# GpSimd makes the low parts of the first stage's left factors, and the first unit's second weights are loaded and split behind the attention's inputs

## The chip, the cores and the metric

The kernel runs on one core of a Trainium2 chip. The metric is the device time of one execution in microseconds. Before the change three runs gave a median of 1994.24 us, from 1993.55 to 1995.27.

## The reference

Three parts follow each other, all in float32.

```python
kv  = einsum('bhsd,bhse->bhde', k, v)            # q, k, v: 4 x 8 x 576 x 64
o   = einsum('bhsd,bhde->bhse', q, kv)
o   = o / sqrt(mean(o*o, -1) + 1e-6) * g_norm
x   = o.transpose(0, 2, 1, 3).reshape(2304, 512)
h   = x @ w_in                                   # 512 x 2048
x   = (max(h, 0) + alpha * min(h, 0)) @ w_out    # 2048 x 512
P   = exp(x @ w_gate - max)                      # 2304 x 8, then 8 rounds that
                                                 # norm its rows and columns
out = sum over e of P[:, e] * (max(x @ w1[e], 0) @ w2[e])   # 8 experts, 512 x 1024 x 512
```

## The kernel before

**Attention.** It goes in 16 turns, one for each batch and pair of heads. A turn loads q, k and v of its pair (three DMAs of 288 KB each), turns q on TensorE (`turn_q`, L926), multiplies k by v (L941), spreads the result (L948), multiplies q by it (L958), and two to three turns later turns the normed result into x (`turn_x`, L972). There are four sets of input buffers, so the loads of turn n + 4 are issued by SyncE when k times v of turn n is done (L352). ScalarE takes q, kv, the squares, the root and x out; VectorE sums the squares (`square_sums`, L683), norms (`norm`, L696 and L700) and builds the block-diagonal kv (`take_kv`, L690). The order on each engine is the order of its code, and waits on semaphores tie the engines together.

**The two networks.** They run as 240 units over stages: a unit is a chunk of 256 hidden columns for a pair of 384-token blocks, and stage 0 is the first pair's eight units of the leaky network. The first product is made by a Strassen-Winograd scheme with seven products (M1, M2, M6, M5, M7, M3, M4, in that order; L1050 to L1053). Each product needs a left factor (A11, A12, S2, S1, S3, S4, A22, in the same order) and a sum of weights. To keep float32 accuracy every operand is split into a high part (rounded to fp32r) and a low part (the rest), and each product is hi x hi + hi x lo + lo x hi. The second product (L1078 to L1080) of unit u - 1 stands between the products of unit u.

**Who makes what for unit 0.** GpSimd takes the differences of the first weights (`differences`, L432 to L437), splits them (L463, L466, L445, L449), splits the second weights of unit 0 (L470, L456), and, once the first half of x is there, makes the sums S1 to S4 of stage 0 (L476 to L482). Then follow, for each later unit, `differences(u)`, `first_low(u)` and `second_low(u - 1)`. ScalarE makes the high parts of the left factors in turns 11 to 15 (`factor_high`, L531, by the table `FIRST_SPLITS`). VectorE makes the low parts (`factor_low`, L726): A11 in turn 13, A12 and S2 in turn 14, S1 in turn 15 (the table `FIRST_LOWS`), and S3, S4 and A22 inside unit 0's step. The product i of stage 0 waits for its low part (`xc_lo`). In unit 0's step on ScalarE, `sums_high(1)` (L564) waits for GpSimd's `differences(1)`, and behind it stand `below_zero(0)` and the high part of C12 (L579); the first product of unit 1 waits for VectorE's low part of C12.

**Loads of weights.** SyncE's stream `load_weights(u)` issues two DMAs of 256 KB for the first weights (L368) and two for the second (L373). `load_weights(0)` stands behind the q, k, v of turn 5, ahead of those of turn 6; `load_weights(1)` and then `load_weights(2)` stand behind the q, k, v of turn 15. From unit 2 on the first weights wait for `b_lo` of the unit before the last, the second for `w2_lo`.

Of the kernel before, what the change touches and what calls it, by code (L numbers as in the profile page):

```python
# [6 lines left out]
F32 = mybir.dt.float32  # L7
F32R = mybir.dt.float32r
ALU = mybir.AluOpType
# [3 lines left out]
P = 128  # L13
# [4 lines left out]
FSET = 1024  # L18
MLP_SETS = 2
# [22 lines left out]
HALF_F = CHUNKS * P  # L42
# [21 lines left out]
def moe_program(nc, q, k, v, g_norm, w_in, w_out, alpha, w_gate, w1, w2, out):  # L64
    ctx = ExitStack()
    with ctx:
# [152 lines left out]
        def unit(u):  # L219

            if u < MLP_UNITS:
                return u // (MLP_SETS * CHUNKS), u // CHUNKS % MLP_SETS, u % CHUNKS
            e = u - MLP_UNITS
            return e // (EXPERTS * CHUNKS), MLP_SETS + e // CHUNKS % EXPERTS, e % CHUNKS
# [23 lines left out]
        def whole(s, i):  # L248

            return place(s, i, x, ring)  # L250

        def high(s, i):
            return slot(ring_parts, s, HIGH_AT[i])

        def low(s, i):

            return place(s, i, x_parts, ring_parts)
# [6 lines left out]


        FIRST_SPLITS = {11: (A11,), 12: (A12,), 13: (S2, S1), 14: (S3, S4), 15: (A22,)}
        FIRST_LOWS = {13: (A11,), 14: (A12, S2), 15: (S1,)}

        def before_last(u):

# [76 lines left out]
        @block.sync  # L347
        def _(sp):
            def load_qkv(b, i):
                for j, src in enumerate((q, k, v)):  # L350
                    view = src[b, 2 * i:2 * i + 2].rearrange("h (p t) d -> p h (t d)", t=TG)
                    sp.dma_start(qkv[i][j].rearrange("p h t d -> p h (t d)"), view)\  # L352
                        .then_inc(kv_in[i] if j else q_in[i], 16)

            def load_weights(u):
                _, s, c = unit(u)
                f = c * P
                if s < MLP_SETS:
                    first = [w_in[:, s * FSET + f + o:s * FSET + f + o + P] for o in (HALF_F, 0)]
                    second = [w_out[s * FSET + f + o:s * FSET + f + o + P, :] for o in (0, HALF_F)]  # L360
                else:
                    e = s - MLP_SETS
                    first = [w1[e, :, f + o:f + o + P] for o in (HALF_F, 0)]
                    second = [w2[e, f + o:f + o + P, :] for o in (0, HALF_F)]
                if u >= 2:
                    sp.wait_ge(b_lo, u - 1)
                for i in range(2):
                    sp.dma_start(raw1[:, u % 2, KT * i:KT * (i + 1), :], first[i].rearrange("(k p) c -> p k c", p=P))\  # L368
                        .then_inc(raw1_in[u % 2], 16)
                if u >= 2:  # L370
                    sp.wait_ge(w2_lo, u - 1)
                for i in range(2):
                    sp.dma_start(raw2[:, u % 2, i, :], second[i]).then_inc(raw2_in[u % 2], 16)  # L373

            for i in range(HEAD_PAIRS):
                load_qkv(0, i)
            for b in range(1, BATCH):
                for i in range(HEAD_PAIRS):
                    sp.wait_ge(kv_done, HEAD_PAIRS * (b - 1) + i + 1)
                    load_qkv(b, i)  # L380
                    if (b, i) == (1, 1):
                        load_weights(0)
            load_weights(1)

            def store(p):
                for t in range(TILES):
                    sp.wait_ge(y_taken, TILES * (sums_before(MLP_UNITS + EXPERTS * CHUNKS * (p + 1)) - 1) + t + 1)
                    for at, n in pieces(p, t):
                        b, tg, r = at // SEQ, at % SEQ // ROWS, at % ROWS
                        rows = out.rearrange("(b p t) d -> b t p d", b=BATCH, t=TG)[b, tg, r:r + n, :]  # L390
                        o = at - (TILES * p + t) * P
                        sp.dma_start(rows, acc[o:o + n, t, :]).then_inc(out_done, 16)

            for u in range(2, UNITS):
                load_weights(u)
                p, s, c = unit(u)
                if p and s == MLP_SETS and c == 2:
                    store(p - 1)
            store(PAIRS - 1)
            sp.wait_ge(out_done, 16 * stores_before(PAIRS, 0))  # L400
# [3 lines left out]
        def _(pool):  # L404
# [49 lines left out]
            def second_low(u):  # L454
                pool.wait_ge(w2_hi, u + 1)
                nc.gpsimd.tensor_tensor(w2l[:, u % 2].rearrange("p i d -> p (i d)"),  # L456
                                        raw2[:, u % 2].rearrange("p i d -> p (i d)"),
                                        w2h[:, u % 2].rearrange("p i d -> p (i d)").bitcast(F32),
                                        ALU.subtract).then_inc(w2_lo, 1)
# [6 lines left out]
            nc.gpsimd.tensor_copy(w1h[:, 0, T1:, :].rearrange("p m c -> p (m c)"),  # L466
                                  tt[:, :, :].rearrange("p m c -> p (m c)")).then_inc(t_hi, 1)
            first_low(0)
            pool.wait_ge(raw2_in[0], 32)
            nc.gpsimd.tensor_copy(w2h[:, 0].rearrange("p i d -> p (i d)"),  # L470
                                  raw2[:, 0].rearrange("p i d -> p (i d)")).then_inc(w2_hi, 1)
            second_low(0)

            a11, a12, a21, a22 = blocks(x, 0)
            pool.wait_ge(x_ready, 2 * (TURNS // 2))
# [4 lines left out]
            nc.gpsimd.tensor_tensor(whole(0, S3), a11, a21, ALU.subtract).then_inc(xsum, 1)  # L480
            pool.wait_ge(xsum, 3)
            nc.gpsimd.tensor_tensor(whole(0, S4), a12, whole(0, S2), ALU.subtract).then_inc(xsum, 1)  # L482

            for u in range(1, UNITS):
                differences(u)
# [194 lines left out]
        def _(dve):  # L680
# [42 lines left out]
            def factor_low(s, i):  # L723
                dve.wait_ge(xsum, 4 * s + 4)
                dve.wait_ge(xc_hi, PRODUCTS * s + i + 1)
                nc.vector.tensor_tensor(low(s, i), whole(s, i), high(s, i).bitcast(F32),  # L726
                                        ALU.subtract).then_inc(xc_lo, 1)
# [110 lines left out]
            def step(u):  # L838
                made = before_last(u) if u < UNITS else None
                if u < UNITS:  # L840
                    s = stage_of(u) + 1
                    if u == 0:
                        square_sums(TAIL_X + 1)
                    side_sum(u, C11, M2, m1s[:, :], 1)
                    side_split(u, C11)
                    if u == 0:
                        factor_low(0, S3)
                        norm(TAIL_X + 1)
                        factor_low(0, S4)
                        square_sums(TAIL_X + 2)  # L850
                        factor_low(0, A22)
                if u == GATE_UNIT + 1:
                    dve.wait_ge(exp_ready, 1)
                    rows(0)
# [44 lines left out]
            for n in range(TURNS):  # L899
                if n >= 2:  # L900
                    square_sums(n - 2)
                    norm(n - 2)
                take_kv(n)
                if n == 3:
                    dve.wait_ge(alpha_ready, 1)
                    nc.vector.tensor_scalar(betaT[:, :], alphaT[:, :], -1.0, 1.0, ALU.mult, ALU.add)\
                        .then_inc(beta_ready, 1)
                for i in FIRST_LOWS.get(n, ()):
                    factor_low(0, i)
            dve.wait_ge(beta_ready, 1)  # L910
            for u in range(UNITS + 1):
                step(u)
# [237 lines left out]
```

## Time and profile before

| | us |
|---|---|
| median of the three runs | 1994.24 |
| profiled execution, its own time | 1995.62 |
| its span | 1993.8 |
| TensorE matmul busy | 1973.4 (99%) |
| VectorE busy | 798.4 (40%) |
| ScalarE busy | 810.3 (41%) |
| GpSimd busy | 1149.3 (58%) |
| mean granted clock of TensorE | 0.997 |

The profiled execution took 1.82 us more than its span, for what lies ahead of the first and behind the last record. The shares of busy time are means over the whole span; the attention and the first two units are its first 93 us, and only there do engines other than TensorE and the DMAs decide. In the profile, PE is TensorE's matmuls, PEld its weight loads, DVE is VectorE, ACT ScalarE, POOL GpSimd, SP SyncE, whose DMA issues are marked SPq. L12 is line 12 of the kernel before.

### The profile page before, as it was taken

Reading aid. Unit: us, or ns where it says so; the run is one execution under the profiler, and the core shown is the slowest. Engines: PE = TensorE matmul, PEld = TensorE weight load, DVE = VectorE, ACT = ScalarE, POOL = GpSimd, SP = SyncE. Lnnn points to the kernel's source line nnn. Section 1 sums busy time; section 2 is a strip of 40 time slices with the busy share of each in tenths; the row PEclk is TensorE's granted clock in tenths of the full one; section 3 lists DMA queues with packets and bytes.
Section 4 is the critical chain, followed back from the end, with each engine's and each line's share of the span. In section 5 each row is a group of like instructions: output and inputs, shape, how many; then the busy total and the mean of one; then the engine's idle time right before and its main releaser. Section 6 shows DMA issues by size and latency. Waiting matters only on the chain.

```text
span 1993.8 us, 26242 instructions
## 1 busy us (share of the span) xinstructions
PE 1973.4 (99%) x10396; PEld 1774.9 (89%) x10396; DVE 798.4 (40%) x1386; ACT 810.3 (41%) x1400; POOL 1149.3 (58%) x860
## 2 busy tenths in 40 slices
PE   8899999999999999999999999999999999999999
PEld 7888988988888898888888888988888888888888
DVE  4755556554454332334323333233432333323333
ACT  5644444444433333434434333344343343333432
POOL 2366466465556666556665566655666655666553
PEclk9999999999999999999999999999999999999999
DMA  9422222222222222222232222222223222222221
GB/s 253 108 64 64 64 64 64 64 64 64 64 64 64 64 65 77 71 64 64 64 107 74 64 64 63 69 80 64 64 64 96 81 68 64 64 64 75 74 64 43
DMA packets 174985, 146.44 MB, mean 73 GB/s; under 512 B 9728, under 2 KB 141840, under 8 KB 174864
## 3 DMA queue, kind: packets, MB, share of 16 engines
q1 hardware_dynamic: 174144, 144.74, 24.7%
q8 instruction: 83, 1.36, 0.3%
q14 instruction: 38, 0.31, 0.1%
q10 hardware_dynamic: 720, 0.03, 0.0%
HBM read 140.01 MB, written 4.72 MB: 73 GB/s over the span
## 4 chain that ended last, share of the span: by engine, by line
PE 96%; DVE 1%; DMA 1%; SPq 0%; issue 0%; ACT 0%; DVEq 0%
PE ps L1080 17%; PE ps L1079 17%; PE ps L1078 16%; PE ps L1052 15%; PE ps L1050 14%; PE ps L1053 14%; DMA qkv<-in_v 1%; PE ps L1094 1%; PE ps L958 1%; PE ps L941 1%; PE ps L1086 0%; PE ps L972 0%; DVE x_parts L726 0%; PE ps L926 0%; SPq L373 0%
## 5 line engine op out<-in xcount | busy, mean ns | idle before, releaser
L445 POOL TENSOR_TENSOR w1l<-raw,w1h 128x768 fp32r<-128x768 f32 x120 | 222.9, 1858 | 756.6 <-PE ps L1053 742.8
L1080 PE MATMUL ps<-w2h,hh 128*128 128x512 f32 x1440 | 571.6, 397 | 0.0
L1079 PE MATMUL ps<-w2l,hh 128*128 128x512 f32 x1440 | 568.7, 395 | 0.0
L1050 PE MATMUL ps<-ring_parts,w1h 128*128 128x384 f32 x1680 | 564.6, 336 | 3.6 <-DVE c L763 1.8
L1053 PE MATMUL ps<-ring_parts,w1l 128*128 128x384 f32 x1680 | 562.5, 335 | 0.0
L1078 PE MATMUL ps<-w2h,hh 128*128 128x512 f32 x1440 | 560.5, 389 | 0.0
L579 ACT ACTIVATE hh<-ps 128x384 fp32r<-128x384 f32 x240 | 118.3, 493 | 618.6 <-DVE ps L763 495.0
L1050 PEld LDWEIGHTS ps<-ring_parts,w1h 128*128 128x128 f32 x1680 | 316.4, 188 | 34.4 <-DVE x_parts L726 2.1
L1052 PE MATMUL ps<-x_parts,w1h 128*128 128x384 f32 x960 | 323.9, 337 | 0.0
L1080 PEld LDWEIGHTS ps<-w2h,hh 128*128 128x128 f32 x1440 | 269.8, 187 | 57.3
L1053 PEld LDWEIGHTS ps<-ring_parts,w1l 128*128 128x128 f32 x1680 | 316.2, 188 | 0.0
L1078 PEld LDWEIGHTS ps<-w2h,hh 128*128 128x128 f32 x1440 | 270.7, 188 | 34.2
L1079 PEld LDWEIGHTS ps<-w2l,hh 128*128 128x128 f32 x1440 | 269.8, 187 | 34.0
L456 POOL TENSOR_TENSOR w2l<-raw,w2h 128x1024 fp32r<-128x1024 f32 x120 | 288.4, 2403 | 8.1 <-ACT w2h L569 8.0
L449 POOL TENSOR_TENSOR w1l<-tt,w1h 128x1024 fp32r<-128x1024 f32 x120 | 289.1, 2409 | 1.2 <-ACT w1h L564 1.2
L752 DVE SCALAR_TENSOR_TENSOR hh<-ps,hh 128x384 fp32r<-128x384 f32 x288 | 160.7, 558 | 228.7 <-ACT hh L592 118.6
L1052 PE MATMUL ps<-ring_parts,w1h 128*128 128x384 f32 x720 | 242.7, 337 | 0.0
L1052 PEld LDWEIGHTS ps<-x_parts,w1h 128*128 128x128 f32 x960 | 181.1, 189 | 16.4
L763 DVE TENSOR_TENSOR c<-ps,m5s 128x384 f32<-128x384 f32 x120 | 66.9, 557 | 247.9 <-PE ps L1053 247.6
L763 DVE TENSOR_TENSOR ps<-ps,m1s 128x384 f32<-128x384 f32 x120 | 68.0, 566 | 235.5 <-PE ps L1053 235.5
L624 ACT ACTIVATE m1s<-ps 128x384 f32<-128x384 f32 x120 | 59.1, 493 | 242.9 <-PE ps L1053 242.9
L1052 PEld LDWEIGHTS ps<-ring_parts,w1h 128*128 128x128 f32 x720 | 135.2, 188 | 16.5
(100 smaller groups left out, 1786.3 us busy)
## 6 DMA issues: line engine op xcount, KB each, us to landing
raw<-in_moe_w SPq DMA_DIRECT2D x384, 256.0 KB, 3.4
raw<-in_moe_w_in SPq DMA_DIRECT2D x48, 256.0 KB, 3.9
raw<-in_moe_w_out SPq DMA_DIRECT2D x48, 256.0 KB, 3.0
qkv<-in_q SPq DMA_DIRECT2D x16, 288.0 KB, 9.2
qkv<-in_k SPq DMA_DIRECT2D x16, 288.0 KB, 7.7
qkv<-in_v SPq DMA_DIRECT2D x16, 288.0 KB, 10.2
out<-acc SPq DMA_DIRECT2D x12, 192.0 KB, 2.5
out<-acc SPq DMA_DIRECT2D x12, 128.0 KB, 2.4
```

The costliest lines, as they stand in the source:

```text
L445: nc.gpsimd.tensor_tensor(w1l[:, u % 2, B22:T1, :].rearrange("p m c -> p (m c)"), r[:, KW:4 * KW], w1h[:, u % 2, B22:T1, :].rearrange("p m ...
L449: nc.gpsimd.tensor_tensor(w1l[:, u % 2, T1:, :].rearrange("p m c -> p (m c)"), tt[:, :, :].rearrange("p m c -> p (m c)"), w1h[:, u % 2, T1 ...
L456: nc.gpsimd.tensor_tensor(w2l[:, u % 2].rearrange("p i d -> p (i d)"), raw2[:, u % 2].rearrange("p i d -> p (i d)"), w2h[:, u % 2].rearran ...
L579: nc.scalar.activation(hh[:, u % 2, 0, j, :], side_bank(u), ACT.Copy if mlp(u) else ACT.Relu)\
L752: return nc.vector.scalar_tensor_tensor(lo, src, 0.0, hi, ALU.max, ALU.subtract)
L763: nc.vector.tensor_tensor(dst, bank, add, ALU.add).then_inc(c_done, 1)
L1050: nc.tensor.matmul(bank, wh, xh, start=i in (M1, M2, M5) and kt == 0, stop=False, skip_group_check=True)
L1052: nc.tensor.matmul(bank, wh, xl, start=False, stop=False, skip_group_check=True)
L1053: last = nc.tensor.matmul(bank, wl, xh, start=False, stop=kt == KH - 1, skip_group_check=True)
L1078: nc.tensor.matmul(ps[:, t, :], hi, wh, start=opens_sum(u) and i == 0, stop=False)
L1079: nc.tensor.matmul(ps[:, t, :], hi, wl, start=False, stop=False)
L1080: last = nc.tensor.matmul(ps[:, t, :], lo, wh, start=False, stop=closes_sum(u) and i == 1)
```

## The change

The seven low parts of stage 0 leave VectorE and go to GpSimd, in one loop behind the four sums, in the order of the products. The split of unit 0's second weights on GpSimd moves behind them. On SyncE the load of weights is cut in two; unit 0's first weights stay where they were, and its second weights go behind unit 1's first weights. No instruction is dropped.

```diff
-        FIRST_LOWS = {13: (A11,), 14: (A12, S2), 15: (S1,)}
@@ SyncE
-            def load_weights(u):
+            def load_first(u):
...
                 if u >= 2:
                     sp.wait_ge(b_lo, u - 1)
...
+            def load_second(u):
...
                 if u >= 2:
                     sp.wait_ge(w2_lo, u - 1)
...
                     if (b, i) == (1, 1):
-                        load_weights(0)
-            load_weights(1)
+                        load_first(0)
+            load_first(1)
+            load_second(0)
+            load_second(1)
...
             for u in range(2, UNITS):
-                load_weights(u)
+                load_first(u)
+                load_second(u)
@@ GpSimd
             first_low(0)
-            pool.wait_ge(raw2_in[0], 32)
-            nc.gpsimd.tensor_copy(w2h[:, 0].rearrange("p i d -> p (i d)"),
-                                  raw2[:, 0].rearrange("p i d -> p (i d)")).then_inc(w2_hi, 1)
-            second_low(0)
...
             nc.gpsimd.tensor_tensor(whole(0, S4), a12, whole(0, S2), ALU.subtract).then_inc(xsum, 1)
+            pool.wait_ge(xsum, 4)
+            for i in range(PRODUCTS):
+                pool.wait_ge(xc_hi, i + 1)
+                nc.gpsimd.tensor_tensor(low(0, i), whole(0, i), high(0, i).bitcast(F32), ALU.subtract)\
+                    .then_inc(xc_lo, 1)
+            pool.wait_ge(raw2_in[0], 32)
+            nc.gpsimd.tensor_copy(w2h[:, 0].rearrange("p i d -> p (i d)"),
+                                  raw2[:, 0].rearrange("p i d -> p (i d)")).then_inc(w2_hi, 1)
+            second_low(0)
 
             for u in range(1, UNITS):
                 differences(u)
@@ VectorE, unit 0's step, and the loop over the turns
                     if u == 0:
-                        factor_low(0, S3)
                         norm(TAIL_X + 1)
-                        factor_low(0, S4)
                         square_sums(TAIL_X + 2)
-                        factor_low(0, A22)
...
-                for i in FIRST_LOWS.get(n, ()):
-                    factor_low(0, i)
```

On GpSimd, between the split of unit 0's weight sums (`w1l<-tt,w1h`) and the first difference of unit 1 (the last row), the program before has:

```order
L449 TENSOR_TENSOR w1l<-tt,w1h 128x1024
L470 CAST w2h<-raw_59 128x1024
L456 TENSOR_TENSOR w2l<-raw_59,w2h 128x1024
L476 TENSOR_TENSOR ring<-x 128x768
L478 TENSOR_TENSOR ring<-ring,x 128x768
L480 TENSOR_TENSOR x<-x 128x2x384
L482 TENSOR_TENSOR ring<-x,ring 128x768
L432 TENSOR_TENSOR tt<-raw_58 128x256
```

and the changed program has there:

```order
L456 TENSOR_TENSOR w1l<-tt,w1h 128x1024
L479 TENSOR_TENSOR ring<-x 128x768
L481 TENSOR_TENSOR ring<-ring,x 128x768
L483 TENSOR_TENSOR x<-x 128x2x384
L485 TENSOR_TENSOR ring<-x,ring 128x768
L489 TENSOR_TENSOR x_parts<-x,ring_parts 128x2x384 x2
L489 TENSOR_TENSOR ring_parts<-ring,ring_parts 128x768 x2
L489 TENSOR_TENSOR x_parts<-x,ring_parts 128x2x384
L489 TENSOR_TENSOR ring_parts<-ring,ring_parts 128x768
L489 TENSOR_TENSOR x_parts<-x,ring_parts 128x2x384
L492 CAST w2h<-raw_59 128x1024
L463 TENSOR_TENSOR w2l<-raw_59,w2h 128x1024
```

The seven low parts (L489) came in behind the four sums, and the two instructions on the second weights (`raw_59`) went from ahead of the sums to behind the low parts; unit 1's differences stand behind them all.

On SyncE the same shows in the loads. `qkv_0`, `qkv_1` and `qkv_2` are q, k and v; `raw_58` is the first weights, `raw_59` the second. Before, between turn 5's v and turn 6's v:

```order
L352 DMA qkv_2_93<-in_v 96x2x384
L368 DMA raw_58<-in_moe_w_in 128x4x128 x2
L373 DMA raw_59<-in_moe_w_out 128x512 x2
L352 DMA qkv_0_94<-in_q 96x2x384
L352 DMA qkv_1_95<-in_k 96x2x384
L352 DMA qkv_2_96<-in_v 96x2x384
```

and in the changed program:

```order
L351 DMA qkv_2_93<-in_v 96x2x384
L364 DMA raw_58<-in_moe_w_in 128x4x128 x2
L351 DMA qkv_0_94<-in_q 96x2x384
L351 DMA qkv_1_95<-in_k 96x2x384
L351 DMA qkv_2_96<-in_v 96x2x384
```

The two DMAs of second weights are gone from this place. Behind turn 15's v the changed program has them, as two of the four in the third row:

```order
L351 DMA qkv_2_99<-in_v 96x2x384
L364 DMA raw_58<-in_moe_w_in 128x4x128 x2
L377 DMA raw_59<-in_moe_w_out 128x512 x4
L364 DMA raw_58<-in_moe_w_in 128x4x128 x2
L377 DMA raw_59<-in_moe_w_out 128x512 x2
```

The third row holds unit 0's and unit 1's second weights together; what follows is unit 2's.

## Rows read from the trace of the kernel before

**Rows 1.** Busy time by stretch: length, busy us of each engine, clock, DMA share, GB/s.

```profile
93.00:1990.00 1897.00, 1894.79 (x9546) 1702.78 (x9544) 741.21 (x1287) 756.19 (x1287) 1116.70 (x823) 1.00 0.22 67
```

**Rows 2.** The chain of waits, turns 6 to 8: start us, us, what.

```profile
22.51 11.49 DMA qkv<-in_v
...
39.25 0.94 PE ps L941 x23
...
42.95 0.92 PE ps L941 x24
```

**Rows 3.** TensorE's timeline, turns 5 and 6: start, us, line, operation, idle before.

```profile
28.31 0.92 PE L941 MATMUL ps<-qkv,qkv 96*64 96x64 f32 x24
...
34.04 1.26 PE L941 MATMUL ps<-qkv,qkv 96*64 96x64 f32 x24 [1.29 <-DMA qkv<-in_v]
```

**Rows 4.** SyncE's timeline, the load of unit 0's second weights.

```profile
16.99 4.19 SPq L373 DMA_DIRECT2D raw<-in_moe_w_out  x2
```

**Rows 5.** Busy time by stretch, columns as in rows 1 (TensorE's matmuls come first).

```profile
20.00:35.00 15.00, 13.04 (x185) 11.87 (x183) 10.87 (x21) 10.18 (x22) 6.06 (x7) 0.98 1.11 269
...
34.40:37.80 3.40, 3.40 (x33) 3.28 (x30) 0.61 (x1) 0.78 (x2) 3.40 (x3) 0.50 1.07 269
...
82.20:85.60 3.40, 1.61 (x11) 1.18 (x9) 3.40 (x5) 2.19 (x6) 2.03 (x2) 1.00 0.05 15
...
89.00:92.40 3.40, 3.40 (x12) 3.40 (x11) 1.53 (x3) 0.49 (x1) 1.81 (x3) 0.50 0.02 5
```

**Rows 6.** DMAs issued from 25.9 to 26.8 and 56.3 to 58.6: size, us to landing.

```profile
qkv<-in_v SPq DMA_DIRECT2D x1, 288.0 KB, 10.8
...
raw<-in_moe_w_out SPq DMA_DIRECT2D x2, 256.0 KB, 7.3
```

**Rows 7.** Timeline of turns 13 and 14, VectorE and ScalarE.

```profile
63.23 1.56 ACT L531 ACTIVATE ring_parts<-ring 128x768 fp32r<-128x768 f32 x2
...
64.37 0.59 DVE L690 COPY kvd<-ps 64x128 f32<-64x128 f32 x2 [0.54 <-PE ps L948]
...
64.70 0.79 ACT L512 ACTIVATE sq<-ps 96x768 f32<-96x768 f32 x1
...
64.99 1.37 DVE L726 TENSOR_TENSOR x_parts<-x,ring_parts 128x768 fp32r<-128x768 f32 x1
```

**Rows 8.** Timeline of unit 0 and the start of unit 1.

```profile
74.25 0.41 PE L1050 MATMUL ps<-ring_parts,w1h 128*128 128x384 f32 x1
...
79.49 0.95 DVE L726 TENSOR_TENSOR x_parts<-x,ring_parts 128x768 fp32r<-128x768 f32 x1
...
83.20 1.82 DVE L726 TENSOR_TENSOR x_parts<-x,ring_parts 128x768 fp32r<-128x768 f32 x1
...
83.47 0.34 PE L1053 MATMUL ps<-ring_parts,w1l 128*128 128x384 f32 x1
...
84.30 1.05 ACT L564 ACTIVATE w1h<-tt 128x1024 fp32r<-128x1024 f32 x1
...
85.41 0.55 DVE L763 TENSOR_TENSOR ps<-ps,u2s 128x384 f32<-128x384 f32 x1
...
85.63 0.66 PE L1050 MATMUL ps<-ring_parts,w1h 128*128 128x384 f32 x1 [1.82 <-DVE c L763]
...
88.48 0.66 PE L1050 MATMUL ps<-ring_parts,w1h 128*128 128x384 f32 x1 [0.59 <-DVE hh L751]
```

**Rows 9.** Timeline of GpSimd.

```profile
37.56 1.04 POOL L470 CAST w2h<-raw 128x1024 fp32r<-128x1024 f32 x1
38.68 2.36 POOL L456 TENSOR_TENSOR w2l<-raw,w2h 128x1024 fp32r<-128x1024 f32 x1
...
58.01 1.81 POOL L482 TENSOR_TENSOR ring<-x,ring 128x768 f32<-128x768 f32 x1
...
65.51 1.43 POOL L433 TENSOR_TENSOR tt<-raw 128x256 f32<-128x256 f32 x1
...
67.83 0.73 POOL L437 TENSOR_TENSOR tt<-raw,tt 128x256 f32<-128x256 f32 x1
```

More of the change, by code:

```diff
@@ L359, in load_weights @@
                     first = [w_in[:, s * FSET + f + o:s * FSET + f + o + P] for o in (HALF_F, 0)]
-                    second = [w_out[s * FSET + f + o:s * FSET + f + o + P, :] for o in (0, HALF_F)]
                 else:
-                    e = s - MLP_SETS
-                    first = [w1[e, :, f + o:f + o + P] for o in (HALF_F, 0)]
-                    second = [w2[e, f + o:f + o + P, :] for o in (0, HALF_F)]
+                    first = [w1[s - MLP_SETS, :, f + o:f + o + P] for o in (HALF_F, 0)]
                 if u >= 2:
@@ L369, in load_weights @@
                         .then_inc(raw1_in[u % 2], 16)
+            def load_second(u):
+                _, s, c = unit(u)
+                f = c * P
+                if s < MLP_SETS:
+                    second = [w_out[s * FSET + f + o:s * FSET + f + o + P, :] for o in (0, HALF_F)]
+                else:
+                    second = [w2[s - MLP_SETS, f + o:f + o + P, :] for o in (0, HALF_F)]
                 if u >= 2:
```

## The prediction, made before the changed kernel ran

> **What bounds the kernel now.** I read busy time by stretch first. From 93 us to 1990 us TensorE's matmuls are busy for 1894.79 of 1897 us [rows 1]: nothing that the change touches lies there, and no wait is left to win. So I went to the first 93 us and read the chain of waits, then the timelines. The reader is to see four places where TensorE isn't the bound.
>
> First, turn 6. TensorE starts k times v of turn 5 at 28.31 and of turn 6 at 34.04, and has stood 1.29 us for turn 6's v [rows 3], which the chain names with 11.49 us from issue to landing [rows 2]. A turn that waits for no DMA takes 42.95 - 39.25 = 3.70 us [rows 2], so turn 6 could have started at 32.01: 2.03 us are lost.
>
> Second, the turn behind that stall. From 34.40 to 37.80 the granted clock is 0.50, which is 1.2 GHz, after a stretch with that stall; turn 6 takes 39.25 - 34.04 = 5.21 us instead of 3.70, 1.51 us lost [rows 2, 3, 5].
>
> Third, turns 13 to 15 and unit 0, where VectorE's low parts stand in the order between steps that TensorE waits for. Unit 0's first matmul is at 74.25, M4's at 85.63 after 1.82 us idle, unit 1's first at 88.48 [rows 8].
>
> Fourth, the clock again: 82.20 to 85.60 has only 1.61 us of matmuls, and from 89.00 to 92.40 the clock is 0.50, with 12 matmuls starting where full speed makes some 20 [rows 5].
>
> **Term A, the load that goes.** The two DMAs of second weights hold SyncE 4.19 us, from 16.99 [rows 4], right ahead of turn 6's q, k and v, and move 2 x 256 KB = 0.52 MB while the DMAs are saturated (share 1.11, 269 GB/s, [rows 5]). At that rate they are 1.95 us of transfer in front of turn 6's v. In that time SyncE can issue turn 6's loads as soon as turn 2 allows. So v lands near 34.0 - 1.95 = 32.05, almost exactly when turn 6 is due by the pace of 3.70 us (32.01). Gain 1.95 us, and no more than 2.03. The supply has to follow: turn 7's v was issued at 26.4 at the latest and took 10.8 us [rows 6], landing near 37.3, with 0.52 MB less ahead of it near 35.3; turn 7 will need it at 32.05 + 3.70 = 35.75. A turn's 3 x 288 KB = 0.88 MB take 3.29 us at 269 GB/s, under 3.70, so the margin grows by 0.4 us a turn. Bounds: 0 if the transfers already in flight share the engines so that v doesn't move, 2.03 if it moves by all.
>
> **Term B, the clock behind it.** With the 1.29 us stall gone, the clock has no reason that I can see to fall: in the stretch 20 to 35, with matmuls busy 13.04 of 15 us even with the stall in it, it is 0.98 [rows 5]. Gain 1.51 us; 0 if some stall stays and the clock falls anyway.
>
> **Term C, turns 13 to 15.** A11's low part holds VectorE from 64.99 for 1.37 us, while the squares of the next turn are ready at 64.70 + 0.79 = 65.49 [rows 7]. Without it their sum starts 0.8 us earlier, and with it root, norm and what ScalarE takes out. But ScalarE has two high parts of 1.56 us at 63.23 in the same turn [rows 7], which the change leaves; they hold the squares back already. The last kv copy of the pace would be at 64.37 + 2 x 3.70 = 71.77 and unit 0 could start some 0.75 us later, at 72.5, against 74.25: at most 1.75 us [rows 7, 8]. At the least it is 0, if ScalarE alone sets these turns. Following ScalarE's order instruction by instruction I get 0.6 us and take that: it is nearer to ScalarE's rows, since S3's, S4's and A22's high parts stay there as well.
>
> **Term D, unit 0.** Three low parts of VectorE go. The last is the dear one: it starts at 83.20 and takes 1.82 us instead of the 0.95 of the one at 79.49 [rows 8], with GpSimd at work beside it. Behind it stand the sum that M4 waits for and then C12's sum at 85.41. M3's last matmul starts at 83.47, and a sum starts 0.43 us behind the start of the last matmul it needs (my estimate from sums that waited for nothing else), so C12's sum could start at 83.90: 1.51 us earlier. From C12's sum to unit 1's first matmul it is 88.48 - 85.41 = 3.07 us, all one chain of VectorE and ScalarE, and that stays. M4 no longer waits, but its 1.82 us are not a gain of their own: its six matmuls end before that chain, and TensorE then idles some 2 us in front of unit 1. Gain 1.5 us; 0.9 at the least (only the doubled part), 1.6 at the most.
>
> **Term E, the clock in unit 1.** From 88.48 to about 92.4 twelve matmuls run at half speed, some 0.32 us apart; at full speed they take 12 x 0.175 = 2.1 us, so 1.85 us are lost. Now TensorE will be idle for about 2 us between M4 and unit 1, and the stretch with 1.61 of 3.40 us busy shows that such a gap can bring the clock down [rows 5]. Whether it does, depends on how it lies; when it does, one stretch of 3.4 us at half speed costs 1.7 us. I take half: 0.9 us gained, between 0 and 1.85.
>
> **What GpSimd pays.** Its low parts have two inputs of 128x768 as its sums do, 1.81 us [rows 9], say 1.89 with the step to the next. With everything 3.46 us earlier, the sums end at 58.01 + 1.81 - 3.46 = 56.4. S2's high part is there at about 60.6, so A11 and A12 are hidden, S2 starts at 60.7, S1 62.6, S3 65.0, S4 66.9, A22 69.3, end 71.2. Then the split of the second weights, 1.04 + 2.36 us [rows 9], to 74.7, and four differences of 0.73 us, to 77.7. Who waits for it: products take their low parts at about 70.2 (A11) to 79.5 (A22), all made. The differences free ScalarE's `sums_high(1)`, which is due, behind the take-outs of x, at about 79.4; behind it stand unit 0's C12 and with it unit 1's first matmul. Slack 1.7 us. The second weights' low part is needed at about 85, made at 74.7. Their load is issued near 54 and a load there took 7.3 us [rows 6], so it lands near 62, against a need at 71.2. SyncE now stands until 74.7 in front of unit 2's second weights, and behind them unit 3's first weights; these come in when the first weights' low part of unit 1 is made, near 80, as before, and nobody needs them before 100. Cost nothing, as long as the 1.7 us hold.
>
> The Trainium skill speaks against this move: "GPSIMD Engine Reference", section 4.1, gives elementwise work on tiles to VectorE, since GpSimd is about twice as slow with two inputs. The trace agrees on the speed, 1.81 against 0.95 us [rows 8, 9]. By that rule alone the change adds 7 x 0.86 = 6 us of work; by the rows it is work on an engine that stood idle. And "SBUF — State Buffer", section "Who interferes with whom", says that a VectorE instruction with two SBUF inputs and a GpSimd instruction that reads SBUF hold each other off, while one with at most one such input doesn't. The 1.82 us and GpSimd's 1.43 us for a 0.73 us difference [rows 8, 9] fit it; by it the low parts on GpSimd meet no rival, as VectorE's remaining steps there read PSUM or one SBUF tile.
>
> **The sum.** 1.95 + 1.51 + 0.6 + 1.5 + 0.9 = 6.46 us. Against the profiled execution, 1995.62 (a span of 1993.8 and 1.82 around it), that is 1989.2 us. The median of the runs, 1994.24, lies 1.4 lower, so 1987.8 from there; some of those runs may have lost less to the clock already and have less to win. I say 1988.0.
>
> **Rivals.**
>
> 1. Turn 6's v doesn't come earlier. For it: it took 11.49 us when the bytes in front of it explain some 7 (1.9 MB at 269 GB/s, my estimate), so later loads share the engines, and issuing them earlier may only move the crowd. Against it: the engines are saturated, and what is not moved is not waited for. A and B are then 0 to 0.5: a gain of 3.0 to 3.5, 1991.0 us. Chance 0.14; in the middle of this lies the 0.2%.
>
> 2. The clock falls for two stretches behind the longer idle in front of unit 1, or again in turn 6. The sum loses E and another 0.9 to 1.5: a gain of 4.1 to 4.7, 1989.9 us. For it: the stretches of 0.50 [rows 5]. Against: TensorE is busy right after. Chance 0.12.
>
> 3. ScalarE doesn't hold VectorE back as I think, and C brings its full 1.75, and the clock stays up: 1.95 + 1.51 + 1.75 + 1.5 + 1.85 = 8.6, 1985.7 us. Chance 0.06.
>
> 4. GpSimd becomes the bound, and the kernel slower. The place is the differences of unit 1. If its low parts are held off as the one difference was (1.43 against 0.73, [rows 9]), each doubles: 7 x 1.85 = 13 us, the differences end at 90.7, `sums_high(1)` comes 11.3 us late, and with 1.05 us for it [rows 8] and 1.8 us for what follows unit 1 starts at 93.5 instead of 88.48: 5 us slower, 1999.2. It decides from an end of the differences past 79.4, and turns into slower than before past some 85.6. Against it: the four sums run beside VectorE's same attention steps at 1.81 us. Chance 0.05, a load of the second weights that lands after 79 included.
>
> 5. The change does what it says but the early gain is given back: a later turn waits for its inputs, since the loads run only 0.4 us ahead at turn 7. Then turns 7 to 10 wait for 0.5 to 1.5 us in all: 1989.3 us. Chance 0.08.
>
> **How the numbers follow.** The forecast has 0.55. What a measurement of this kernel can tell from no change is about 0.2%, 4 us, so faster is under 1990.25. The forecast, rival 3, rival 5, and most of rival 2 are faster; of rival 1 a quarter. 0.55 + 0.06 + 0.07 + 0.08 + 0.04 = 0.80. Slower is most of rival 4, 0.04. The rest, 0.16, is the same. The range takes the forecast with its clock both ways (1986.2 to 1989.6) and rivals 2, 5 and 1 up to 1991.2; rival 3 and rival 4 are left out.
>
> **What would show it.** Right: no wait for v at turn 6 of over 0.3 us and k times v of turn 6 near 32.0; clock 1.00 from 34 to 38; unit 0's first matmul near 70.2 and unit 1's near 82.9; no idle in front of M4; GpSimd's low parts near 1.81 us and its differences of unit 1 done by 78; no 1.82 us instruction on VectorE. Wrong: turn 6 still at 34 (A, B); unit 0's first matmul to unit 1's first still 14.2 us apart (D); ScalarE idle in front of `sums_high(1)` for GpSimd (rival 4); or another stretch of half clock at 83 to 90 longer than 3.4 us (E).

## The result

| | before | after |
|---|---|---|
| median of 18 runs, us | 1995.37 (1993.55 to 1997.44) | 1991.16 (1989.33 to 1993.42) |
| profiled execution, its span | 1995.62, 1993.8 | 1989.33, 1987.5 |
| mean granted clock in it | 0.997 | 1.000 |

The ratio after to before is 0.998, 95% interval 0.9972 to 0.9987: 4.0 us faster, between 2.6 and 5.6. The forecast was 6.46 us. The two profiled executions differ by 6.3, so the profiles seem to bear it out; the runs don't, and the experiments below look for the reason.

### The profile page after: what moved, and what is told of

It is laid out like the page before. It is cut to its first block, busy times and chain, and to the rows that moved or that the text cites. A ratio compares the mean times of both kernels' runs of the same rounds, so it can differ in the third digit from the quotient of the medians.

```text
span 1987.5 us, 26236 instructions
## 1 busy us (share of the span) xinstructions
PE 1968.2 (99%) x10396; PEld 1770.3 (89%) x10396; DVE 791.5 (40%) x1379; ACT 810.7 (41%) x1400; POOL 1161.7 (58%) x867
## 3 DMA queue, kind: packets, MB, share of 16 engines
q8 instruction: 83, 1.36, 0.3%
## 4 chain that ended last, share of the span: by engine, by line
PE 97%; DVE 1%; DMA 1%; ACT 0%; issue 0%; SPq 0%
PE ps L1087 17%; PE ps L1086 17%; PE ps L1085 16%; PE ps L1059 15%; PE ps L1057 15%; PE ps L1060 15%; DMA qkv<-in_v 1%; PE ps L965 1%; PE ps L1101 1%; PE ps L948 1%; PE ps L1093 0%; PE ps L979 0%; PE ps L933 0%; DVE acc L904 0%; SPq L351 0%
## 5 line engine op out<-in xcount | busy, mean ns | idle before, releaser
L1057 PE MATMUL ps<-ring_parts,w1h 128*128 128x384 f32 x1680 | 563.2, 335 | 3.5 <-DVE hh L763 2.8
L1057 PEld LDWEIGHTS ps<-ring_parts,w1h 128*128 128x128 f32 x1680 | 315.6, 188 | 34.0 <-issue 3.8
```

What stands on the lines that cost most here:

```text
L1057: nc.tensor.matmul(bank, wh, xh, start=i in (M1, M2, M5) and kt == 0, stop=False, skip_group_check=True)
```

## The profile after

Behind the first 93 us TensorE is busy all the time, as before. Columns as in [rows 1], first that stretch, then the one that was at half clock before:

```profile
93.00:1985.00 1892.00, 1888.52 (x9512) 1697.22 (x9510) 736.76 (x1279) 751.49 (x1278) 1117.15 (x823) 1.00 0.22 68
...
34.40:37.80 3.40, 2.71 (x41) 2.34 (x40) 2.70 (x5) 2.47 (x6) 2.66 (x2) 1.00 1.09 258
```

TensorE's timeline of the changed kernel; L948 is k times v (L941 before), L965 q times kv, L1057 the first matmul of a product (start, us, line, operation, idle before):

```profile
27.31 0.92 PE L948 MATMUL ps<-qkv,qkv 96*64 96x64 f32 x24
...
31.52 0.92 PE L948 MATMUL ps<-qkv,qkv 96*64 96x64 f32 x24 [0.49 <-DMA qkv<-in_v]
...
35.14 0.42 PE L948 MATMUL ps<-qkv,qkv 96*64 96x64 f32 x6
36.23 0.80 PE L948 MATMUL ps<-qkv,qkv 96*64 96x64 f32 x18 [0.67 <-issue]
...
45.74 1.44 PE L965 MATMUL ps<-kvd,qT 128*96 128x128 f32 x11 [0.82 <-issue]
...
64.32 0.27 PE L948 MATMUL ps<-qkv,qkv 96*64 96x64 f32 x2 [0.48 <-issue]
...
67.30 0.92 PE L948 MATMUL ps<-qkv,qkv 96*64 96x64 f32 x24
...
71.50 0.41 PE L1057 MATMUL ps<-ring_parts,w1h 128*128 128x384 f32 x1 [0.28 <-DVE kvd L702]
...
80.72 0.34 PE L1057 MATMUL ps<-ring_parts,w1h 128*128 128x384 f32 x1
...
84.00 0.41 PE L1057 MATMUL ps<-ring_parts,w1h 128*128 128x384 f32 x1 [2.07 <-DVE hh L763]
```

The reader is to see three things. Turn 6 starts at 31.52 instead of 34.04 and waits 0.49 us for its v instead of 1.29 [rows 3], and the clock stays up. Then the gain shrinks: TensorE stops in the middle of k times v of turn 7 (6 matmuls, a gap, 18 more), inside the q times kv that stands behind turn 9's k times v, and again in turn 14, and no semaphore releases it (`<-issue`). These rows are new, nothing of the kind stands between turn 7 and turn 13 before. Last, M4 no longer waits (80.72), and unit 1 starts 84.00 - 71.50 = 12.50 us behind unit 0, not 14.23 [rows 8].

GpSimd, in the stretch that could have turned against the change:

```profile
57.76 3.59 POOL L489 TENSOR_TENSOR x_parts<-x,ring_parts 128x768 fp32r<-128x768 f32 x2
...
70.54 1.82 POOL L489 TENSOR_TENSOR x_parts<-x,ring_parts 128x768 fp32r<-128x768 f32 x1 [0.61 <-ACT ring_parts L543]
72.31 1.03 POOL L492 CAST w2h<-raw 128x1024 fp32r<-128x1024 f32 x1
73.43 2.38 POOL L463 TENSOR_TENSOR w2l<-raw,w2h 128x1024 fp32r<-128x1024 f32 x1
...
78.08 0.74 POOL L444 TENSOR_TENSOR tt<-raw,tt 128x256 f32<-128x256 f32 x1
```

Low parts of 1.8 us, no wait for the second weights, the differences done at 78.8. ScalarE takes them up at 80.37, unit 0's C12 sum is at 80.91:

```profile
80.37 1.06 ACT L576 ACTIVATE w1h<-tt 128x1024 fp32r<-128x1024 f32 x1
...
80.91 0.57 DVE L775 TENSOR_TENSOR ps<-ps,u2s 128x384 f32<-128x384 f32 x1 [1.02 <-PE ps L1060]
```

The starts of k times v (`L941`, then `L948`) and of the units split the 6.3 us of span:

| from, to | before | after | gained |
|---|---|---|---|
| start to turn 6 | 34.04 | 31.52 | 2.52 |
| turn 6 to turn 7 | 5.21 | 3.62 | 1.59 |
| turn 7 to turn 15 | 30.20 | 32.16 | -1.96 |
| turn 15 to unit 0 | 4.80 | 4.20 | 0.60 |
| unit 0 to unit 1 | 14.23 | 12.50 | 1.73 |
| unit 1 to the end | 1905.3 | 1903.5 | 1.8 |

Two of these rows hold less than they seem to. Of the first 2.52 us, 1.00 is there at turn 5 already (27.31 against 28.31), ahead of the load that moved: turn 2 starts at 16.52 instead of 17.53, and over the fourteen profiles of this case it starts anywhere from 15.84 to 17.78. And the 1.96 us are lost in turns 7 and 9 alone; from turn 14 to turn 15 it is 4.34 us in both, since TensorE waited 0.37 us for x there before.

## The experiments

Ratios are to the kernel before on the same chip, with the 95% interval. The granted clock of every run is known too, and turned out to be the key: 1.000 is no stretch of half clock, 0.999 one of 3.4 us (or the short one that may stand at the very end), 0.998 two, 0.997 three or more. Where in an execution the stretches lie, only a profile says.

| kernel | median, us | ratio |
|---|---|---|
| e1 changed kernel again | 1991.14 | 0.9978 (0.9969 to 0.9986) |
| e2 second weights' move only | 1995.11 | 1.0002 (0.9993 to 1.0011) |
| e3 low parts only | 1991.77 | 0.9985 (0.9976 to 0.9994) |
| e4 changed, filled | 1989.76 | 0.9971 (0.9960 to 0.9981) |
| e5 before again | 1994.69 | 0.9994 (0.9985 to 1.0003) |
| e6 before, load doubled | 1996.97 | 1.0006 (0.9997 to 1.0015) |
| e7 before, filled | 1994.35 | 0.9993 (0.9984 to 1.0001) |
| e8 changed, filled, paced | 1988.60 | 0.9962 (0.9949 to 0.9976) |
| e9 e8 again | 1988.98 | 0.9966 (0.9954 to 0.9979) |
| e10 e8, loads back | 1989.24 | 0.9972 (0.9964 to 0.9981) |
| e11 before, filled, paced | 1992.79 | 0.9987 (0.9979 to 0.9996) |
| e12 changed, paced | 1989.72 | 0.9969 (0.9958 to 0.9980) |

**e1, the changed kernel again.** No edit. 

> The changed kernel as it is. Its first profile shows 6.3 us of span less than before, while the medians differ by 4.2. Theory A (clock): the profile fell in an execution whose clock stayed at 1.00; most fall to half clock once, behind the idle of 2.07 us in front of unit 1, and lose 1.7 us. Then this profile has a clock of 0.999 with chance 2 in 3, its low stretch lies between 84 and 90 us, and everything up to unit 1's first matmul is where it was (84.0 within 0.5 us). Theory B (fetch): the spread comes from the gaps of 0.7 to 0.8 us inside k times v of turn 7 and q times kv of turn 9, which vary in length from one execution to the next; then unit 1's first matmul moves by 1 to 2 us between the two profiles. Rival C: the difference lies behind 93 us; then the stretch from unit 2 on is longer here by over 1 us.

Measured: clock 0.999 in the profile. Two stretches of it, columns as in [rows 1], and TensorE's start of turn 6 and of unit 1:

```profile
82.60:86.00 3.40, 1.33 (x9) 1.04 (x8) 2.74 (x6) 0.94 (x3) 3.19 (x4) 1.00 0.53 154
86.10:89.50 3.40, 3.40 (x12) 3.19 (x11) 1.95 (x5) 0.49 (x1) 2.00 (x3) 0.50 0.02 5
```

```profile
33.00 0.92 PE L948 MATMUL ps<-qkv,qkv 96*64 96x64 f32 x24 [0.77 <-DMA qkv<-in_v]
...
85.21 0.41 PE L1057 MATMUL ps<-ring_parts,w1h 128*128 128x384 f32 x1 [2.07 <-DVE hh L763]
```

The low stretch lies behind the idle, as theory A has it. Unit 1's first matmul moved by 1.21 us, which is theory B's number, but not by its gaps: turn 6 started 1.48 us later (33.00 against 31.52), and turn 7 to turn 15 took 0.28 us less. From unit 1's first matmul to the end of the span it is 1905.2 us, against 1903.5 in the first profile; of these 1.7 us the stretch at half clock explains all (rival C falls). The runs of the changed kernel tell how often the clock falls: of the first 18, 5 have 1.000 and average 1989.9, 12 have 0.999 and average 1991.6, one 0.998 and 1993.4; of e1's 11, 6 have 1.000. Together 11 of 29 escape. The first profile was the fastest of the 18.

**e2, the second weights' move only.** The loop of low parts is taken off GpSimd again, and `FIRST_LOWS` and the three `factor_low` calls of unit 0 put back. 

> Only the second weights of unit 0 move (their load on SyncE and their split on GpSimd); the seven low parts stay on VectorE. Forecast terms A and B alone: 3.46 us. Theory B (fetch) takes up to 2.0 of it back in turns 7 and 9: 1.5 us left, 1993.9 if before is 1995.4, with gaps of 0.7 to 1.1 us in TensorE's row where no semaphore is waited for. If the gaps come only with the low parts on GpSimd, there are none here, the full 3.5 us stand, 1991.9. Rival (the load wasn't the cause of turn 6's stall): 1995.4, turn 6's k times v near 34.

Measured: nothing gained, 1.0002. Turn 6 starts at 31.34 without a wait, turn 7 has a gap of 0.57 us. But turn 15 to unit 0 takes 5.58 us instead of 4.80. GpSimd stood 6.40 us for the second weights, which land near 63, and so its differences, now late, meet VectorE's low parts:

```profile
66.16 1.21 DVE L734 TENSOR_TENSOR x_parts<-x,ring_parts 128x768 fp32r<-128x768 f32 x1
67.29 1.47 DVE L734 TENSOR_TENSOR ring_parts<-ring,ring_parts 128x768 fp32r<-128x768 f32 x1
```

```profile
63.06 1.04 POOL L488 CAST w2h<-raw 128x1024 fp32r<-128x1024 f32 x1 [6.40 <-DMA raw<-in_moe_w_out]
...
66.50 1.45 POOL L440 TENSOR_TENSOR tt<-raw 128x256 f32<-128x256 f32 x1
67.92 1.43 POOL L441 TENSOR_TENSOR tt<-raw 128x256 f32<-128x256 f32 x1
```

The first two take 0.96 us each when alone, GpSimd's two 0.73. So this part costs 0.8 us by itself, and only with the low parts off VectorE is it free. One count speaks against the load as the only cause of a low stretch in the turns: 4 of these 11 runs have 0.997 and average 1998.2, the other 7 average 1994.3, with the load moved; of the 29 runs of the kernel before beside them 3 have 0.997.

**e3, the low parts only.** The second weights of unit 0 are loaded and split on GpSimd where the kernel before has them (against the changed kernel):

```diff
                         load_first(0)
+                        load_second(0)
             load_first(1)
-            load_second(0)
             load_second(1)
...
             first_low(0)
+            pool.wait_ge(raw2_in[0], 32)
+            nc.gpsimd.tensor_copy(w2h[:, 0]...)
+            second_low(0)
```

> Only the seven low parts move to GpSimd; the second weights of unit 0 are loaded and split where they were. Forecast terms C, D and E alone: 0.6 + 1.5 + 0.9 = 3.0 us, 1992.4 if before is 1995.4. Turn 6 stalls as before (34.0) and runs at half clock. If the clock theory A holds, term E is 0 in the typical execution: 2.3 us, 1993.1. If the gain of the whole change came from the low parts alone, 1991.2.

Measured: 0.9985, 3.0 us (1.2 to 4.8), as forecast for C, D and E. The surprise is turn 6. The load stands where it stood before, and its k times v starts at the pace of 3.75 us behind turn 5's, with no wait:

```profile
28.31 0.92 PE L948 MATMUL ps<-qkv,qkv 96*64 96x64 f32 x24
...
32.06 0.92 PE L948 MATMUL ps<-qkv,qkv 96*64 96x64 f32 x24
```

**e4, the idle in front of unit 1 filled.**

```diff
+            def keep_busy(count):
+                for _ in range(count):
+                    nc.tensor.matmul(ps[:, 0, 0:BLK], w1h[:, 0, T4, 0:P], high(0, A22)[:, 0, :], start=True, stop=True)
...
+                    if (u, i) == (0, M4):
+                        keep_busy(10)
```

> The changed kernel with ten matmuls of 128x384 more, behind M4 of unit 0, into a PSUM bank that nothing uses there; their result is used by nothing. They take 10 x 0.175 = 1.75 us of the 2.07 us in which TensorE idles in front of unit 1. Theory A (clock): the clock stays at 1.00 in all executions, and the median falls to that of the changed kernel's executions with clock 1.00, 1989.9, so 1.3 to 1.7 us under the changed kernel, with a smaller spread. Rival: the fall of the clock has another place (turns 7 and 9, or the start), or costs nothing: no difference, or 0.3 us slower.

Measured: 1989.76, all seven runs with a clock of 1.000. TensorE:

```profile
82.51 1.90 PE L1065 MATMUL ps<-ring_parts,w1h 128*128 128x384 f32 x10
84.75 0.41 PE L1057 MATMUL ps<-ring_parts,w1h 128*128 128x384 f32 x1 [0.34 <-DVE hh L763]
```

Unit 1 starts 12.52 us behind unit 0, as without them, and the fall of the clock is gone in seven runs of seven, against 6 of e1's 11. Theory A holds. The medians of e1 and e4 are 1.4 us apart; their intervals overlap.

**e5, before again.** No edit. 

> The kernel before as it is, for a second profile. In the low-parts-only kernel the load of the second weights stood where it stands before, and turn 6 still started at 32.06 with no wait for its v. Theory D (one execution): the stall of 1.29 us at turn 6 and the half clock behind it, from which terms A and B were taken, belong to the one execution that was profiled. Then this profile has turn 6's k times v near 32 and turn 7's 3.7 us later, a clock of 0.998 (the two low stretches around unit 1 remain), and TensorE has gaps without a releaser in turns 7 and 9, as the three other kernels have. Rival (terms A and B are real): turn 6 again near 34 with a wait for in_v, clock 0.997.

Measured: clock 0.997, but not for the reason of the first profile. No turn waits for in_v; TensorE stops for 2.23 us inside the q times kv that stands in turn 4's slot, and the clock falls behind that:

```profile
25.27 0.93 PE L958 MATMUL ps<-kvd,qT 128*96 128x128 f32 x7
28.43 0.71 PE L958 MATMUL ps<-kvd,qT 128*96 128x128 f32 x5 [2.23 <-issue]
...
36.71 0.94 PE L941 MATMUL ps<-qkv,qkv 96*64 96x64 f32 x24
```

```profile
26.50:30.00 3.50, 1.57 (x16) 1.49 (x15) 0.62 (x3) 0.83 (x2) 1.25 (x2) 1.00 1.09 281
30.00:36.80 6.80, 6.77 (x54) 6.35 (x54) 3.50 (x6) 3.29 (x7) 6.64 (x7) 0.50 1.10 254
```

And the 79 runs of the kernel before beside the experiments say how rare a clock of 0.997 is: 11 have it, 51 have 0.998, 17 have 0.999, none 1.000. Both profiles of the kernel before are of the rare kind. Both theories missed a part: the stall at turn 6 is not in every execution (D), but there was one of another kind here.

**e6, the load doubled.**

```diff
                         load_weights(0)
+                        for j in range(2):
+                            sp.dma_start(raw2[:, 1, j, :], w_out[...]).then_inc(extra_in, 16)
+            sp.wait_ge(extra_in, 32)
             load_weights(1)
```

> The kernel before, with two more DMAs of 256 KB behind unit 0's second weights, ahead of turn 6's q, k and v, so that twice as many bytes of second weights stand there; nothing uses what they bring. Terms A and B as forecast: turn 6's v lands 1.95 us later still, so the kernel is 2 to 3.5 us slower than before. Theory D: the pace of the turns holds (turn 6 due at 32.0) when v comes in time, and 0.52 MB more take it over that edge in most executions; then again 1 to 3 us. If 0, the loads at this place cost nothing at all, as the loads-only kernel suggests, and what turn 6 waits for is something else.

Measured: 1.0006, from 0.6 us faster to 3.0 us slower, so no change that can be told. Turn 6 waits 0.99 us for its v in the profile and starts at 33.14, the clock stays up until unit 1. In this execution twice the bytes made a shorter stall than the first profile's.

**e7, before filled.** `keep_busy(8)` ahead of M4 of unit 0, `keep_busy(3)` behind it. 

> The kernel before with eight matmuls of 128x384 ahead of unit 0's M4 and three behind it, whose result is used by nothing; they lie in its idle times of 1.82 and 0.6 to 1.3 us. Theory A (clock): unit 1's first matmul stays where it is, the two low stretches around it go, and the median falls by the 1.85 us of term E (up to 2.2), the clock rises from 0.998 to 1.000. Together with the filled changed kernel this says what the change is worth with the clock taken out: 1994.97 - 1.9 = 1993.1 against 1989.8, so 3.3 us. Rival (the clock costs nothing there, since VectorE sets unit 0's pace): 0.

Measured: 0.9993, from 0.2 us slower to 3.2 us faster, so the median alone doesn't tell theory A from its rival. The clock does: 5 of 11 runs reach 1.000 (average 1993.2), where none of the 79 unfilled ones did; 6 don't (1995.1). In the profile it is 1903.5 us from unit 1's first matmul to the end, against 1905.3 and 1905.5 in the two of the kernel before. The profile, of one of these 6, shows what keeps it from 1.000: turn 6 waits 1.42 us for its q and 1.36 for its v, and from 34.6 to 38.0 the clock is at half.

**e8 and e9, loads one turn later.**

```diff
-                    sp.wait_ge(kv_done, HEAD_PAIRS * (b - 1) + i + 1)
+                    sp.wait_ge(kv_done, HEAD_PAIRS * (b - 1) + i + 1 + (8 <= HEAD_PAIRS * b + i < 15))
```

> The changed kernel with the ten idle-time matmuls, and with the q, k and v of turns 8 to 14 issued one turn later each, so that 0.88 MB less wait in the DMA queues. Theory B (fetch): the gaps of 0.5 to 1.1 us in turns 7, 9 and 14 come from an instruction fetch of TensorE that stands behind these loads; with a shorter line it arrives in time, the gaps go or fall under 0.3 us each, and the kernel gains 1.5 to 2.5 us on the filled one, near 1987.7. Rival 1: the fetch takes its time whatever the loads do: gaps as before, 1989.8. Rival 2: the later loads come too late, turns wait for their v, slower than 1989.8 by 1 us or more, with waits for in_v in turns 8 to 14.

> The paced and filled changed kernel once more, as the yardstick of this chip: 1988.6 or 0.9962 of before again, spread under 2 us, turns of 3.69 us from turn 5 to turn 13.

Measured: 1988.60 and 1988.98, ten runs within 1.5 us. The turns run through at 3.70 us, with no gap in turns 7 and 9 (e8, TensorE):

```profile
35.38 0.95 PE L948 MATMUL ps<-qkv,qkv 96*64 96x64 f32 x24
...
43.99 1.48 PE L965 MATMUL ps<-kvd,qT 128*96 128x128 f32 x12
...
46.47 0.92 PE L948 MATMUL ps<-qkv,qkv 96*64 96x64 f32 x24
```

A turn's v now takes 7.5 us from issue to landing (issued at 32 to 33.6), where it took 11.6 in the changed kernel (issued 32.4 to 33.9). What the gaps are, the DMA view of short stretches shows. The queue of instructions moves one packet of 16 KB between 33.0 and 34.8 in the changed kernel, and one between 30.5 and 33.0 in e8 (queue, packets, MB, share):

```profile
q8 instruction: 1, 0.02, 4.2%
```

```profile
q8 instruction: 1, 0.02, 3.0%
```

Where TensorE stops in these turns, it is at the same matmuls whatever the kernel: behind the seventh of turn 4's q times kv (2.23 us in e5, 0.17 in e8, 0.44 in e9), behind the sixth of turn 7's k times v (the first profile after, e2, e3, e4, e12), behind the first of turn 9's q times kv, in front of turn 12's k times v (0.37 us, e1 alone), and behind the 22nd of turn 14's k times v. A place in the program, not in the data. And stretches of 0.1 us in the DMA view show five packets of that queue from 20 to 67 us in every profile, one ahead of each place (e2, e8 and e10 have a sixth, at 66.5 or later). For turn 7:

| profiles | from the packet to turn 7's k times v | TensorE there |
|---|---|---|
| e4; e2; e12; e3; after | 1.3; 1.6; 1.7; 1.7; 1.8 us | stops, goes on 2.6 to 2.9 us behind the packet |
| e6; e10; e1; e9; e8; e5; before; e7; e11 | 2.5; 2.9; 3.0; 3.4; 4.0; 4.1; 5.1; 5.5; 7.0 us | passes |

No profile breaks the order, and all 28 such gaps of 0.25 us or more in turns 4 to 14 of the fourteen profiles end 2.4 to 3.0 us behind a packet. So TensorE waits there for instructions. Pacing brings the packets sooner: from turn 7's place to the next packet it is 3.8 to 6.2 us in the five paced profiles, and 6.1 to 7.0 in eight of the nine others (5.3 in the first profile before).

**e10, the loads back.** e3's edit on top of e8's. 

> The paced and filled changed kernel with the load and the split of unit 0's second weights back where the kernel before has them. With the idle clock and the queue noise taken out, the difference to the one above is what moving that load is worth. Terms A and B as forecast: 2 to 3.5 us slower than the one above, turn 6 waits for its v and is followed by half clock. Theory D (A and B were one execution's): under 1 us, turn 6 waits for its v 0 to 1 us and the clock stays.

Measured: median 1989.24 against 1988.98 on the same chip, but three of the eleven runs are at 1992.7 to 1993.5, with clocks of 0.998 and 0.999, and the ratios are 1.2 us apart, with intervals that overlap. That is under the 2 to 3.5 us of terms A and B. In its profile, one of the eight with a clock of 1.000, turn 6 waits 0.41 us.

**e11, before filled and paced.** 

> The kernel before, paced and filled the same way. Theory B (fetch): pacing gains on the filled kernel before what it gained on the filled changed one, 1.2 to 2 us, so 1992 to 1993. From unit 0's first matmul to unit 1's it stays 14.22 us, against 12.50 with the low parts on GpSimd, and from turn 15's k times v to unit 0's first matmul 4.80 against 4.20: 2.3 us between this kernel and the one with only its low parts moved (e10), which is what terms C and D come to.

Measured: 0.9987 against e7's 0.9993, pacing worth 1.2 us here. Unit 0 to unit 1 takes 14.23 us as forecast, but turn 15 to unit 0 takes 5.19 us: one of VectorE's low parts, at 70.05, took 1.34 us, with GpSimd's last difference of unit 1 at 69.85 to 70.57. In the profile turn 6 waits 2.84 us for its q and 1.31 us for its v:

```profile
32.49 0.72 PE L926 MATMUL ps<-ident,qkv 96*128 96x96 f32 x6 [2.84 <-DMA qkv<-in_q]
...
34.77 1.52 PE L941 MATMUL ps<-qkv,qkv 96*64 96x64 f32 x24 [1.31 <-DMA qkv<-in_v]
```

**e12, the changed kernel paced.** 

> The changed kernel, paced, without the matmuls in the idle time. It needs only one condition of SyncE's to be changed. Theory A and B add up: it is 1.3 us slower than the filled one, for the fall of the clock behind 2.07 us of idle, and 1 to 2 us faster than the changed kernel, 0.9968 of before or 1989.5. Rival: without the gaps the line is steadier and the clock doesn't fall: as fast as the filled one.

Measured: 1989.72, 0.9969. Four runs with 0.999 (average 1990.5), three with 1.000 (1988.4). Its one profile has three of the gaps still, 0.67, 0.28 and 0.75 us: pacing makes them rarer, it doesn't rule them out.

## Why the prediction failed, and where it held

**Term A (1.95 us) and term B (1.51 us): the step that failed.** They were read from a stall and a half clock in one execution, and priced as if every execution had them. In the profiles with the load in its old place turn 6 starts without a wait (e3), with waits for q and v of 0.4 us (e10), 1.0 (e6, doubled), and 1.8, 2.8 and 4.2 (the first, e7, e11), or is overtaken by another stop (e5); with the load behind the attention it waits 0 to 1.0 us in seven profiles. With TensorE's idle around unit 1 filled one can count it by the clock: with the load in the old place 14 of 33 runs (e7, e10, e11) have a stretch of half clock, and cost 1.9 to 3.9 us more than their fellows; with the load behind the attention 2 of 17 (e4, e8, e9) show 0.999, both within 0.7 us of the others. So the mechanism is there, but in place of the forecast's 3.46 us it is worth some 1: 0.8 to 1.7 us on the mean if it strikes 14 times in 33 at 1.9 to 3.9 us, 1.4 us between e1 and e3, 1.2 between the ratios and 0.3 between the medians of e9 and e10, and 0.4 in e2 with its 0.8 us of collision added. Each difference between two kernels has an interval wider than itself. How often it strikes isn't settled either: the kernel before has 0.997 in 11 of 79 runs, but a run with one low stretch in the turns and one around unit 1 shows 0.998 like the others, and e2 has extra stretches with the load moved. The remark in the prediction that transfers in flight might share the engines was the right doubt, with a chance of 0.14; its rival 1, at 1991.0 us, came nearest to the measured 1991.16, though turn 6's v did come earlier in the profiles.

**What was not in the sum: the instruction fetch.** Once turn 6 starts on time, TensorE reaches a fixed place of its program before its instructions do, and gives back 0.3 to 1.1 us at each of up to three places, 1.96 us in the first profile after, in turns 7 and 9. The kernel before pays it too, in its usual executions: turn 7 to turn 15 takes 31.3 to 31.4 us in e5, e6 and e7, 31.9 and 32.2 in the changed kernel's two profiles (33.2 in e4), and 30.2 only in the one that I read. Whether the change loses by it isn't shown: e2, with the load moved, takes 31.3 us, and e3, with the load back, 31.9. Rival 5 had the giving-back (turns 7 to 10, 0.5 to 1.5 us) but with the wrong waiter: no turn waited for its data. Pacing the loads takes 1.0 to 1.8 us off by the ratios (e8 and e9 against e4, e11 against e7, e12 against e1); each pair's intervals overlap, the sign is the same in all. That the gaps are the fetch rests on the packets: the time from packet to place tells, in all fourteen profiles, whether TensorE stops in turn 7.

**Term C: right, 0.6 us.** Turn 15 to unit 0 takes 4.80 or 4.81 us in the four unpaced profiles with before's order and 4.20 or 4.21 in all eight with the low parts on GpSimd.

**Term D: right in kind, 1.5 forecast, 1.73 measured, above its own upper bound of 1.6.** 14.21 to 14.23 us in six profiles against 12.47 to 12.52 in eight. C12's sum starts 9.41 us behind unit 0's first matmul, where the forecast had 83.90 - 74.25 = 9.65. The GpSimd side held: the differences end at 78.8 instead of 77.7, with unit 0 starting 1.3 us later than forecast; low parts at 1.8 us; rival 4 has nothing for it.

**Term E (0.9 us): not shown wrong.** Two ways of counting disagree. Filling the idle takes 1.4 us off both kernels by the ratios (e7, e4), and by that the change would win nothing here; but each of the two numbers has an interval of some 3 us. The profiles are sharper. From unit 1's first matmul to the end of the span it is 1905.3 to 1906.1 us in the four unfilled profiles with the low parts on VectorE (before, e2, e5, e6), and 1903.5 and 1903.6 in the two filled ones: the clock costs 1.8 to 2.6 us there. With the low parts on GpSimd it is 1905.1 or 1905.2 us with a low stretch (e1, e3, e12) and 1903.5 to 1903.7 without (five profiles): 1.6 us, in 18 of 29 runs of the changed kernel, so 1.0 on the mean. That leaves 0.8 to 1.6 us for term E, if the kernel before always loses as in these four; its 17 runs with 0.999 may lose less. The first profile after escaped altogether, which is why it showed 1.8.

The sum of what is left, 0.6 + 1.7 and 0.8 to 1.6, is 3.1 to 3.9 us for the low parts, where e3 says 3.0 (1.2 to 4.8); with 0.3 to 1.7 for the load it is 3.4 to 5.6, where the runs say 4.0 (2.6 to 5.6). So nothing has to be missing, and the forecast's excess lies in A and B.

**A version that beats both.** e8 and e9: 0.9962 and 0.9966 of before, 7 us, against 4.0 of the change; e12 shows that the loads' pace alone, one condition of SyncE's, brings 0.9969.

## What to carry to other kernels

Before a stall in a profile becomes a term of a sum, ask whether every execution has it: the granted clock of each run, counted by value, told here that the profiled execution was one in seven. Two profiles of one kernel differed by 1.5 us at turn 6, as much as some of the terms. In a stretch in which the DMAs are saturated, what TensorE waits for next may be its own instructions; loads that are issued earlier than they are needed lengthen that line, and holding them back one turn gained each time here, 1.0 to 1.8 us. A helper engine's slow work is free only where it meets nobody: the same split cost 0.8 us beside VectorE's low parts and nothing without them.

## What the runs showed of the hardware

TensorE stopped in the middle of a run of matmuls for 0.3 to 2.23 us with no semaphore involved, at fixed places of its program, with the DMA engines at a share of 1.05 to 1.10, and went on 2.4 to 3.0 us behind a 16 KB packet of the instruction queue. The granted clock fell to 0.50 behind stretches with single idles of 1.29 to 2.23 us (1.33 us of matmuls in e1, 1.57 in e5, 1.61 before, 2.04 in e7), but not each time: the same idle of 2.07 us in front of unit 1 was followed by a fall in e1 and by none in the first profile after. Ten matmuls without use filled that idle (e4, 3.11 us of matmuls from 81.3 to 84.7), moved unit 1 by 0.02 us and, of seven runs, left none with a fall. Beside GpSimd's work VectorE's low parts took 1.21 to 1.83 us instead of 0.95.
